# Query remainder packed onto the other row half, so that attention scores take two matmul passes

### Which function is being tuned?

```python
scale = 1.0 / np.sqrt(D)
scores = scale * np.matmul(q, k.transpose(0, 1, 3, 2))
causal = np.triu(np.ones((S, S), dtype=bool), k=1)
scores = np.where(causal, -1000000000.0, scores)
scores = scores - scores.max(-1, keepdims=True)
a = np.exp(scores)
a /= a.sum(-1, keepdims=True) + 1e-09
local = np.matmul(a, v)
...
x = _moe_ref(x=x, **moe_kwargs)          # a = x@w1, b = x@w2, (a*b@w3)@w_out
return _moe2_ref(x=x, **moe2_kwargs)     # four experts of relu(x@w1)@w2, weighted
```

### What does the change do?

The query tile `qS[a]` now has head a's rounded queries on its own rows and their remainder on the other 64 rows; before, one tile had both heads' rounded queries and the other their remainders. The rounded keys of each head are copied by ScalarE to the other row half as well (two copies of 64x576 per step, behind the queries' copies and ahead of phi's two operations), where zeros stood; the key remainders keep their zeros. One pass then gives q_hi·k_hi + q_lo·k_hi, the other q_hi·k_lo. The split of the queries takes two operations on 64 rows on ScalarE and on VectorE, in place of one on 128 rows. Two start-up memsets fall away.

```diff
             def q_part(n):
                 act.wait_ge(qT_done, n + 1)
-                copy(qT[0][:, 0:S], tokens(b=0), SCALE).then_inc(q_hi, 1)
+                for a in range(2):
+                    r = slice(a * D, (a + 1) * D)
+                    copy(qS[a][r, 0:S], tokens(r, 0), SCALE).then_inc(q_hi, 1)
...
+            def k_again(n, u):
+
+                act.wait_ge(k_hi, n + 1)
+                copy(kT[0][0][D:P, :], f(kT[0][0][0:D, :])).then_inc(k_twice, 1)
+                act.wait_ge(t_hi, u + 1)
+                copy(kT[1][0][0:D, :], f(kT[1][0][D:P, :])).then_inc(k_twice, 1)
...
             phi_part(0)
             q_part(0)
             k_part(0, 0)
+            k_again(0, 0)
...
                 if not last:
                     k_part(n + 1, u_k)
                     q_part(n + 1)
+                    k_again(n + 1, u_k)
                     phi_part(n + 1)
...
-                for x in range(2):
-                    dve.memset(f(kT[a][x][other, :]), 0.0)
+                dve.memset(f(kT[a][1][other, :]), 0.0)
...
             def q_rest(n):
-                dve.wait_ge(q_hi, n + 1)
-                dve.scalar_tensor_tensor(qT[1][:, 0:S], tokens(b=0), SCALE, f(qT[0][:, 0:S]), ALU.mult,
-                                         ALU.subtract).then_inc(q_lo, 1)
+                for a in range(2):
+                    r, other = slice(a * D, (a + 1) * D), slice((1 - a) * D, (2 - a) * D)
+                    dve.wait_ge(q_hi, n * 2 + a + 1)
+                    dve.scalar_tensor_tensor(qS[a][other, 0:S], tokens(r, 0), SCALE, f(qS[a][r, 0:S]), ALU.mult,
+                                             ALU.subtract).then_inc(q_lo, 1)
...
-                    for x, y in PASSES:
-                        m = pe.matmul(ps[:, bank, 0:w], qT[x][:, i * P:(i + 1) * P], kT[a][y][:, k0:k0 + w],
-                                      start=(x, y) == PASSES[0],
-                                      stop=(x, y) == (0, 0) and bank != banks[-1][0])
+                    for y in (1, 0):
+                        m = pe.matmul(ps[:, bank, 0:w], qS[a][:, i * P:(i + 1) * P], kT[a][y][:, k0:k0 + w],
+                                      start=y == 1, stop=y == 0 and bank != banks[-1][0])
...
-                    pe.wait_ge(q_lo, n + 2)
+                    pe.wait_ge(q_lo, n * 2 + 4)
+                    pe.wait_ge(k_twice, n * 2 + 4)
```

More of the change, by code:

```diff
@@ L104, in memory_attention_two_moe_kernel @@
         w3T = [t[:, O_W3:O_W3 + F] for t in ht]
-        qT = [t[:, O_Q:O_Q + QT * P] for t in ht]
+        qS = [t[:, O_Q:O_Q + QT * P] for t in ht]
         kT = [[t[:, O_K:O_K + S] for t in ht], [t[:, O_KB:O_KB + S] for t in wa]]
@@ L190, in memory_attention_two_moe_kernel @@
         k_hi = sem("k_hi")
+        k_twice = sem("k_twice")
         phimin_made = sem("phimin_made")
@@ L668, in _ @@
                 other = slice((1 - a) * D, (2 - a) * D)
-                for x in range(2):
-                    dve.memset(f(kT[a][x][other, :]), 0.0)
+                dve.memset(f(kT[a][1][other, :]), 0.0)
                 dve.memset(f(mr[a][other, :]), 0.0).then_inc(zeros_made, 1)
-            dve.memset(f(qT[0][:, S:QT * P]), 0.0)
-            dve.memset(f(qT[1][:, S:QT * P]), 0.0).then_inc(t_lo, 1)
+            dve.memset(f(qS[0][:, S:QT * P]), 0.0)
+            dve.memset(f(qS[1][:, S:QT * P]), 0.0).then_inc(t_lo, 1)
             dve.memset(prob[0][4], 0.0).then_inc(x_summed, 1)
@@ L1086, in _ @@
             pe.wait_ge(x_lo, 1)
-            pe.wait_ge(q_lo, 1)
+            pe.wait_ge(q_lo, 2)
+            pe.wait_ge(k_twice, 2)
             pe.wait_ge(t_lo, 1 + 1)
```

### What does the profiler show before the change?

One profiled execution on the slowest core, in us unless ns is written; L12 is line 12 of the kernel. 1 busy time (PEld: TensorE's weight loads), 2 busy tenths in 40 slices (PEclk: granted clock), 3 DMA queues, 4 the chain that ended last, 5 costly groups with the idle time before them and its releaser, 6 DMA issues.

```text
span 783.2 us, 11318 instructions
## 1 busy us (share of the span) xinstructions
PE 746.9 (95%) x4184; PEld 677.4 (86%) x4184; DVE 340.9 (44%) x614; ACT 272.1 (35%) x571; POOL 116.9 (15%) x137
## 2 busy tenths in 40 slices
PE   4789899999989999999999999999999999999998
PEld 3678777777779999999999888998889988899886
DVE  6788888878874221222342222422214222152111
ACT  4667767777662221221332201322003220042100
POOL 3255555455530000002000000000000000000000
PEclk9899999999999999999999999999999999999999
DMA  4431232122231000000330110301203002010011
GB/s 132 132 88 40 57 96 68 32 89 67 64 94 41 1 1 1 1 1 4 104 107 1 55 54 0 107 0 38 69 0 107 0 28 79 0 54 0 22 44 54
DMA packets 44171, 37.87 MB, mean 48 GB/s; under 512 B 32752, under 2 KB 33776, under 8 KB 44144
## 3 DMA queue, kind: packets, MB, share of 16 engines
q1 hardware_dynamic: 44144, 37.52, 16.3%
HBM read 35.15 MB, written 2.36 MB: 48 GB/s over the span
## 4 chain that ended last, share of the span: by engine, by line
PE 86%; DVE 5%; issue 3%; ACT 3%; SPq 1%; DMA 1%; DVEq 0%; POOL 0%; ACTq 0%; POOLq 0%
PE ps L1155 26%; PE ps L1166 25%; PE ps L1110 13%; PE ps L1123 6%; PE ps L991 4%; PE ps L950 3%; PE ps L938 3%; PE ps L965 2%; PE ps L931 2%; DVE ht_lo L661 1%; DVE negmax L740 1%; DVE wb_lo L661 1%; PE ps L1007 1%; ACT wb_hi L469 1%; ACT acc L513 1%
## 5 line engine op out<-in xcount | busy, mean ns | idle before, releaser
L639 ACT ACTIVATE ht_hi<-ps 128x384 fp32r<-128x384 f32 x96 | 47.3, 492 | 233.4 <-PE ps L1155 233.4
L1155 PE MATMUL ps<-xt_hi,wa_hi 128*128 128x384 f32 x384 | 128.3, 334 | 0.0
L1155 PE MATMUL ps<-xt_hi,wa_lo 128*128 128x384 f32 x384 | 128.3, 334 | 0.0
L1155 PE MATMUL ps<-xt_lo,wa_hi 128*128 128x384 f32 x384 | 128.3, 334 | 0.0
L1166 PE MATMUL ps<-wb_hi,ht_hi 128*128 128x512 f32 x288 | 112.1, 389 | 0.0
L1166 PE MATMUL ps<-wb_lo,ht_hi 128*128 128x512 f32 x288 | 112.1, 389 | 0.0
L1166 PE MATMUL ps<-wb_hi,ht_lo 128*128 128x512 f32 x288 | 112.0, 389 | 0.0
L901 DVE SCALAR_TENSOR_TENSOR ht_lo<-ps,ht_hi 128x384 fp32r<-128x384 f32 x96 | 53.4, 557 | 121.9 <-ACT ht_hi L639 121.9
L912 DVE SCALAR_TENSOR_TENSOR acc<-ps,dpe,acc 128x512 f32<-128x512 f32 x36 | 27.0, 751 | 154.1 <-PE ps L1166 154.1
L1155 PEld LDWEIGHTS ps<-xt_hi,wa_lo 128*128 128x128 f32 x384 | 72.1, 188 | 0.1
L1155 PEld LDWEIGHTS ps<-xt_lo,wa_hi 128*128 128x128 f32 x384 | 72.1, 188 | 0.1
(11 more groups left out here) (130 smaller groups left out, 1303.8 us busy)
## 6 DMA issues: line engine op xcount, KB each, us to landing
stage<-in_moe_w_dram SPq DMA_DIRECT2D x48, 512.0 KB, 3.6
out_dram<-acc SPq DMA_DIRECT2D x9, 256.0 KB, 2.0
q_sb<-in_q_dram SPq DMA_DIRECT2D x16, 128.0 KB, 2.3
k_sb<-in_k_dram SPq DMA_DIRECT2D x16, 128.0 KB, 2.3
v_sb<-in_v_dram SPq DMA_DIRECT2D x16, 128.0 KB, 2.2
stage<-in_moe_w_out_dram SPq DMA_DIRECT2D x3, 512.0 KB, 4.6
z_sb<-in_z_prev_dram SPq DMA_DIRECT2D x8, 64.0 KB, 3.9
acc<-in_moe_w_out_dram SPq DMA_DIRECT2D x1, 512.0 KB, 5.4
```

The costliest lines, as they stand in the source:

```text
L639: act.activation(ht[0][:, ff * T + t * NC:ff * T + (t + 1) * NC], ps[:, j % 4, 0:NC], ACT.Relu)\
L1155: m = pe.matmul(ps[:, j % 4, 0:NC], wa[x][:, c * F + ff * P:c * F + (ff + 1) * P], xt[y][:, c * T + t * NC:c * T + (t + 1) * NC], start=c ...
```

### How fast was the old version?

| | before |
|---|---|
| median of three runs | 784.9 us (784.49 to 786.37) |
| span of the profiled execution | 783.2 us |
| PE busy over the span | 746.9 us (95%) |
| DVE busy over the span | 340.9 us (44%) |
| ACT busy over the span | 272.1 us (35%) |
| stretch 151 to 188 us (attention): PE, DVE, ACT, POOL busy | 34.38, 30.40, 25.70, 20.91 of 37 us |
| granted TensorE clock in that stretch | 1.00 |
| share of the chain that ended last: L950, over the span | 3% |

### What did the forecast say?

No single engine was taken as the limit in the attention steps, with VectorE packed in both halves. Seven steps at 0.3 us (2.1 us), less about 1 us from last step and start, gave +1.1 us: 786.0 us, range 780.5 to 790.5.

### What happened to the run time?

The kernel needs nearly the same time, 0.26% more.

The changed kernel took 789.09 us (median of 20 runs, 787.71 to 790.68) against 786.68 us for the kernel before on the same chips (20 runs, 784.49 to 790.07): ratio 1.0026, 95% interval 1.0015 to 1.0038, so 1.2 to 3.0 us slower. The prediction was 786.0 us against 784.9, that is +1.1 us, with a range of 780.5 to 790.5.

What follows compares the result with a forecast made beforehand.

Steps and rivals of the forecast that it cites:

- seven steps at +0.3 us each: Attention steps with new copies: second half about 0.4 us longer, first half about 0.1 us shorter; 2.1 us over seven steps.
- the last step and the start: Last attention step, which has no new copies, and the kernel's start: together give back about 1 us.
- The removed pass: Scores on TensorE: one pass in three removed, 0.94 us a head, 15 us for all sixteen, the most that can be won.
- The second half of a step: Attention step from VectorE's phi operation on: grows by about 0.4 us, VectorE's delay less the shorter later score groups.
- VectorE 0.9 us late at phi: VectorE reaches its 1.44 us phi operation about 0.9 us late, after about 0.4 us of slack, and hands that on.
- 0.50 us of shorter scores: TensorE's path behind VectorE's phi operation: only the two later score groups shrink, 0.50 us together.
- phi's first operation on ScalarE: Three more ScalarE copies, 0.55 us apart, make phi's operations start about 1.65 us later.
- VectorE's only idle time in the second half: VectorE runs almost without a gap through a step's second half, idle there only 0.24 us.
- The first half of a step: First half of an attention step: VectorE is packed there too, and it returns about 0.1 us.
- The named way to the other side: Phi operation shortens away from GpSimd's work, VectorE catches up, half the pass time counts: 7 us go, 778 us.

### Why was the prediction right, and where it missed?

The prediction said that the two-pass scores would win nothing, since the added copies delay VectorE by more than TensorE saves, and summed it to +1.1 us. Measured were +2.1 us (ratio 1.0026, 1.0015 to 1.0038), 789.09 us, within its range of 780.5 to 790.5. The direction and the mechanism held; that the sum came so close is in part luck, as terms that were off by more than the result cancelled (seven steps at +0.3 us each, where the middle ones came to +0.1 and the first to +0.6; the last step and the start at -1 us, where they gave back 0.4; and no term for the clock).

**The main cause.** ScalarE's added copies, ahead of work that VectorE and then TensorE wait for, cost more than the shorter scores bring. The removed pass was estimated at 0.94 us per head of matmul time, 15 us in all (the score matmuls were busy 64.08 us before and 49.99 after), but leaving it out alone, with nothing added, made the kernel only 4.0 us faster (2.3 to 5.7), and a step 0.53 us shorter. The added work takes more: with all of it in place and three passes again a step was 0.61 us longer than before, and the kernel 5.2 us slower (3.7 to 6.6). These two whole times contain stretches at a lower TensorE clock, in the first step of both and at the gated products of the second, so the account rests on the five middle steps, where the clock was full in every profile. Most of the added cost is the two key copies ahead of phi on ScalarE: without them a step took 26.02 us instead of 26.50, so they cost 0.48 us a step; the query split in two operations on ScalarE and VectorE costs the other 0.15 (26.02 against 25.87). Together 0.63 us against 0.53 us saved gives the +0.10 us a step that the profile shows. The rest of the loss is in the first step and in TensorE's clock. The first step lost 0.58 us; there too the chain of waits now runs through the copies, and the stretch from the key transposes to the phi transposes grew by 0.78 us (16.69 to 17.47), its rest shrank by 0.20.

**Where the gain went.** That 15 us is the most that can be won, and that little of it reaches the time, was right. With the pass left out and nothing added, TensorE was busy 7.9 us less in five steps (122.16 to 114.30), and they took 2.7 us less; the other 5.2 us became waits.

**The second half of a step** was forecast to grow by 0.4 us: VectorE 0.9 us late at phi (a function of the queries, two operations on ScalarE and a long one on VectorE), less 0.50 us of shorter scores. It grew by 0.54 us (15.13 to 15.67). The transposes of the probabilities behind VectorE were 0.91 us late (8.69 against 7.78 us after the key transposes), as forecast. The steps on the way were each undersized: phi's first operation on ScalarE came 2.07 us late, not 1.65, as the added operations start 0.67 to 0.71 us apart and not the 0.55 read from one pair; VectorE reached its phi operation 1.28 us late, not 0.9, but there that operation took 1.07 us instead of 1.44. The two errors cancel. That VectorE's only idle time in the second half is 0.24 us was a misreading: ahead of its phi operation it waited 0.57 and 1.05 us as well. The later of these waits shrank to 0.38 us with the copies, and a new one of 0.95 us, for ScalarE, came behind it.

**The first half of a step** was forecast to give back 0.1 us and gave back 0.45 (11.27 to 10.82). This is the mis-sized term: per step the sum was +0.1 and not +0.3 us. With one pass left out and nothing added that stretch was 0.16 us shorter (11.11), with the query split besides 0.43 us (10.84). So VectorE wasn't packed in the whole of that stretch; in it, before, it waited 0.48, 0.53 and 0.58 us. Why the query split shortens it by 0.27 us was not tried.

**The last step and the start** were forecast to give back about 1 us, and that failed. The end gave back 0.4 us (1.52 us behind at the last phi transposes, 1.15 at the last products with v). The start gave back nothing (the first step begins at 35.73 us in both profiles), and the first step lost 0.58 us where 0.3 was counted.

**The clock was missing from the sum.** In the profiled execution of the changed kernel TensorE's clock was at its lower level, 1.2 GHz, for 6.8 us at the start of the gated products, where TensorE alone sets the pace; that is 2.3 of the 3.4 us between the two spans. TensorE had waited 0.93, 0.33, 0.49 and 1.27 us in the 5 us ahead of the last products with v, in the kernel before practically as long. The Trainium skill ("TensorE: Matmul & The Clock Gate", Part 1) says that the hardware watches TensorE's activity in windows that run free of the kernel, so the same kernel meets them at another phase each time; the runs agree, as executions of the kernel before had mean granted clocks from 0.987 to 0.998, and in one group those at 0.987 took 789.0 to 789.8 us and those at 0.996 took 784.6 to 785.4. With ten unread matmuls in those waits, both kernels kept the full clock there in their profiles; then the kernel before took 785.54 us and the changed one 786.99. So the change itself costs about 1.45 us, and the clock adds roughly 0.7 of the 2.1 us; that part is the difference of two medians and no better known than half a microsecond or so.

**The named way to the other side** (phi's operation shortens, half of the pass time counts, 778 us) did half happen: it shortened to 1.07 us, but with nothing added only a third of the pass time counts (2.7 of 7.9 us in five steps), and of the 0.53 us a step the key copies alone take back 0.48. That it shortened because it no longer met GpSimd's work was not tried.

**Open.** Without the key copies the regular steps are 0.38 us shorter than before, yet the kernel took 787.19 us against 787.91 (ratio 0.9990, 0.9977 to 1.0003), and with the waits filled 785.36 against 785.54. Its first step is 2.5 to 3 us longer. A VectorE operation at 2.54 us instead of 1.21 and a lower clock are in that step in both traces. The clock alone can do most of it: with only a pass left out that operation took 1.21 us, the clock was low from 45.7 to 52.5 us, and the first step was 2.18 us longer than before. Without the key copies it was low for a shorter time, 48.9 to 52.2 us, which costs at most 1.7 us (an estimate: half of that time), beside the 1.33 us of the long operation. No run separates the two, and why the clock falls in the first step of some kernels and not of others stays open.

### What carries over to other kernels?

Before trading matmul passes for copies, mark the wait behind each shortened group: the part of a pass that TensorE waits away again is worth nothing, here two thirds of the matmul time saved. Price the added copies where they stand in the order of their engine: two copies of 0.68 us ahead of work that everyone waits for cost 0.48 us a step, nearly as much as the pass left out brought (0.53). And where a stage that only TensorE paces follows some microseconds of waits, look at the granted clock there before explaining a small difference; a few unread matmuls in the waits narrowed the scatter from 5.2 to 1.6 us and showed the change itself.

### What did the runs show of the hardware?

Ten more matmuls of 512 columns made the kernel before faster, 786.97 to 785.54 us (ratio 0.9978, 0.9963 to 0.9992). In its profile TensorE's clock stayed at 2.4 GHz into the stage that it paces, and the long executions, which had the lowest granted clocks (789.0 to 789.8 us at a mean of 0.987), were gone.

ScalarE's copy of 576 elements from PSUM took 0.65 us on 64 rows as on 128, so the split of one copy in two doubled its time; from SBUF to the other row half it took 0.67 to 0.68 us.

A VectorE subtraction of two SBUF operands (128x1024) took 1.21 us in one kernel and 2.54 in another while GpSimd worked on SBUF, and GpSimd's own multiplication took 2.80 us where VectorE's was short and 1.25 where it was long. GpSimd's rows, of the kernel after and then of the one without key copies:

```profile
45.34 2.80 POOL L422 TENSOR_TENSOR v_sb<-v_sb,gate_rest 128x640 f32<-128x640 f32 x1
```

```profile
45.19 1.25 POOL L422 TENSOR_TENSOR v_sb<-v_sb,gate_rest 128x640 f32<-128x640 f32 x1
```

The Trainium skill ("SBUF — State Buffer", Who interferes with whom) states that such a VectorE instruction and a GpSimd instruction that reads SBUF exclude each other; the traces agree, as only one of the two was stretched each time. In the six profiles with the short VectorE operation GpSimd's multiplication was recorded 0.26 to 0.48 us ahead of it, in the two with the long one 0.2 us behind it; that this order decides was not tried.
